# Attention stage of an attention, MoE and FFN kernel: one bias table a head, weighted sums with stationary values in two column halves, and inverse sums spread by GpSimd and turned by TensorE

## The edit

Four things change in the attention.

- The bias table: instead of two tables (256 columns a head for most tiles, 128 for the first of a batch), made on VectorE from mask tables that GpSimd makes, there is one of 288 columns a head, a plain multiple of one distance table in which a masked column holds 2^38. ScalarE makes it for three heads and GpSimd for five. The keys of a tile are laid out anew to fit (own keys first), and the second tile's loads are issued by themselves.
- The weighted sums: the values are the stationary operand (64 columns) and the turned probabilities move (128 columns). The two heads of a pair go to the two halves of the partitions, in turn. The sums come out turned, so they alternate between banks 6 and 7, and `turn_rows` is not needed.
- The inverse sums now lie across the wrong axis. GpSimd spreads each over its head's 64 columns (`inv_row`), TensorE turns that into bank 2 (`turn_inverse`), ScalarE copies it to SBUF (`take_inverse`), and VectorE multiplies the sums with it (`divide`). Bank 2 also takes scores, so the second half of a tile's scores waits for that copy.
- The split of the rows reads SBUF; its rest is taken by GpSimd (`second_rows`). In the first up product the logits come one step later.

```diff
+            def divide(n, slot):
+                dve.wait_ge(s_icol, n + 3)
+                dve.wait_ge(s_pv, n * HP + (HP + 2))
+                dve.wait_ge(s_xrest, n + 1)
+                nc.vector.tensor_tensor(out=x_row[:, slot, :], in0=sums_bank(n)[:, :], in1=inv_col[:, :],
+                                        op=ALU.mult).then_inc(s_xdiv, 1)
...
                 for j in range(-AHEAD, TT * HP):
                     n, hp = divmod(j, HP)
-                    if j >= HP and hp == 0:
-                        dve.wait_ge(s_exp, n * H)
-                        invert_sums(n - 1, (n - 1) % 2)
+                    if j >= 0 and hp == 2:
+                        dve.wait_ge(s_exp, n * H + H)
+                        if n:
+                            dve.wait_ge(s_irow, n)
+                        invert_sums(n, n % 2)
                     if j >= 0 and hp < HP - 1:
                         take(n, n % QT, hp)
-                    if j >= HP and hp == 0:
-                        normalise(n - 1, (n - 1) % 2, 1)
-                    if (j + AHEAD) // HP == 1:
-                        pair_bias((j + AHEAD) % HP)
-                    if j + AHEAD < HP:
-                        pair_bias0(j + AHEAD)
...
                     if j >= HP and hp == HP - 1:
-                        rows_rest(n - 1)
+                        divide(n - 1, (n - 1) % 2)
...
+                for h in range(BY_ACT, H):            # GpSimd, BY_ACT = 3
+                    pool.tensor_scalar(bias[:, h, :], dist[:, :], -SLOPE[h] / SCALE, None, ALU.mult)\
+                        .then_inc(s_pbias, 1)
...
+                        pool.wait_ge(s_inv, n * 2 + 2)
+                        pool.wait_ge(s_iturn, n + 1)
+                        pool.tensor_tensor(
+                            out=inv_row[:, :, :],
+                            in0=exp_inv[:, :].rearrange("p (h a) -> p h a", a=1).to_broadcast([P, H, D]),
+                            in1=ones[:, 0:D].rearrange("p (a d) -> p a d", a=1).to_broadcast([P, H, D]),
+                            op=ALU.mult).then_inc(s_irow, 1)
...
+                def take_inverse(n, src):             # ScalarE
+                    act.wait_ge(s_iturn, n + 2)
+                    act.wait_ge(s_xdiv, n + 2)
+                    nc.scalar.copy(inv_col[:, :], src[:, :]).then_inc(s_icol, 1)
...
+                act.wait_ge(s_tab0, 8)
+                for h in range(BY_ACT):
+                    nc.scalar.activation(bias[:, h, :], dist[:, :], ACT.Copy, scale=-SLOPE[h] / SCALE)\
+                        .then_inc(s_bias, 1)
...
+                            if i >= 2 and h == 2:     # after the third exponential of tile n
+                                take_inverse(n - 2, inverse_bank(0))
...
                 def scores(b, i, two):
                     pe.wait_ge(s_tt, (b * QT + i) * H + (4 * two + 4))
+                    if two:
+                        pe.wait_ge(s_icol, b * QT + i + 1)
...
-                        for a in range(2):
-                            h = 2 * hp + a
-                            for side in range(0 if i else 1, 2):
-                                last = pe.matmul(bank[6][:, h * D:(h + 1) * D], probT[:, hp % 2, a, side, :],
-                                                 v_sb[:, i, side, h * D:(h + 1) * D],
-                                                 start=(side == 0 or i == 0), stop=(side == 1))
+                        for side in range(2 if i else 1):
+                            for a in range(2):
+                                h = 2 * hp + a
+                                last = pe.matmul(sums_bank(i)[a * D:(a + 1) * D, hp * P:(hp + 1) * P],
+                                                 v_sb[:, i, side, h * D:(h + 1) * D], probT[:, hp % 2, a, side, :],
+                                                 start=(side == 0), stop=(side == 1 or i == 0))
                         last.then_inc(s_pv, 1)
+
+                    def turn_inverse(n, dst):
+                        pe.wait_ge(s_irow, n + 1)
+                        for k in range(KT):
+                            last = pe.transpose(dst[:, k * P:(k + 1) * P],
+                                                inv_row[:, 2 * k:2 * k + 2, :].rearrange("p h d -> p (h d)"),
+                                                ident[:, :])
+                        last.then_inc(s_iturn, 1)
...
+                        if hp == 1:
+                            pe.wait_ge(s_tt, (b * QT + i) * H + (H + 8))
+                        if i and hp == 1:
+                            turn_inverse(b * QT + i - 1, inverse_bank(0))
-                        if i and hp == 2:
-                            turn_rows(b * QT + i - 1, (i - 1) % 2)
```

More of the change, by code:

```diff
@@ L17 @@
 NEG = -1.0e9
+FAR = 2.0 ** 38
+COLS = 2 * P + GCOLS
 AHEAD = 3
@@ L91, in attention_moe_ffn @@
         v_sb = sb(att, "v_sb", [P, QT, 2, HD])
-        rel_i = sb(att, "rel_i", [P, P], I32)
-        col_i = sb(att, "col_i", [P, P], I32)
-        rel = sb(att, "rel", [P, P])
+        rel_i = sb(att, "rel_i", [P, COLS], I32)
+        col_i = sb(att, "col_i", [P, P + GCOLS], I32)
+        rel = sb(att, "rel", [P, COLS])
         x_row = sb(att, "x_row", [P, 2, HD])
+        inv_row = sb(att, "inv_row", [P, H, D])
+        inv_col = sb(att, "inv_col", [P, HD])
         neg_max = sb(att, "neg_max", [P, 2, H])
@@ L104, in attention_moe_ffn @@
         probT = sb(band, "probT", [P, 2, 2, 2, P])
[L106 to L115, removed]
+        bias = sb(band, "bias", [P, H, COLS])
+        near = sb(band, "near", [P, COLS])
+        wide = sb(band, "wide", [P, COLS])
+        dist = sb(band, "dist", [P, COLS])
+        glob = sb(band, "glob", [P, GCOLS])
         band.close()
@@ L182, in attention_moe_ffn @@
         s_xn = sem("s_xn")
+        s_irow = sem("s_irow")
+        s_iturn = sem("s_iturn")
+        s_icol = sem("s_icol")
+        s_xdiv = sem("s_xdiv")
+        s_xrest = sem("s_xrest")
         s_xt = sem("s_xt")
@@ L261, in attention_moe_ffn @@
         DIRECT = 2
+        BY_ACT = 3
         def split_of(parts, i):
@@ L268, in raw_of, with sums_bank, inverse_bank @@
             return q_sb[:, i, :, :], k_sb[:, i, :, :]
+        def sums_bank(n):
+            return bank[6 + n % 2]
+        def inverse_bank(n):
+            return bank[1 if n == TT - 1 else 2]
         def path(eng):
@@ L282, in load @@
                 tiles = LOADS[part]
-                keys, blocks = (slice(0, 2 * P), slice(0, 2)) if part else (slice(P, 2 * P), slice(1, 2))
+                keys, blocks = (slice(0, 2 * P), slice(0, 2)) if part else (slice(0, P), slice(0, 1))
                 sp.dma_start(q_sb[:, tiles, :, :], qT[b, :, tiles]).then_inc(s_qk[part], 16)
-                if b or part:
-                    sp.dma_start(k_sb[:, tiles, :, keys], k_band[b, :, tiles, :, keys]).then_inc(s_qk[part], 16)
+                sp.dma_start(k_sb[:, tiles, :, keys], k_band[b, :, tiles, :, keys]).then_inc(s_qk[part], 16)
                 sp.dma_start(v_sb[:, tiles, blocks, :], v_band[b, :, tiles, blocks]).then_inc(s_v[part], 16)
[L290 to L293, removed]
+            for part in range(len(LOADS)):
+                load(0, part)
             sp.dma_start(raw_up[:, :, :].rearrange("p k n -> p (k n)"), w_up[0, 0]).then_inc(s_rup, 16)
@@ L299, in _ @@
                 sp.wait_ge(s_pv, 2 + HALF * HP)
-                load(1, 0)
-                load(1, 1)
+                for part in range(3):
+                    load(1, part)
                 sp.wait_ge(s_pv, 2 + 2 * HALF * HP)
-                load(1, 2)
-                load(1, 3)
+                for part in range(3, len(LOADS)):
+                    load(1, part)
             with sp.Else():
                 sp.wait_ge(s_pv, 2 + QT * HP)
[L307 to L310, removed]
+                for part in range(len(LOADS)):
+                    load(1, part)
             def load_weights(e, j):
@@ L332, in _ @@
         def _(pool):
-            nc.gpsimd.iota(rel_i[:, :], pattern=[[-1, P]], base=0, channel_multiplier=1).then_inc(s_iota, 1)
-            nc.gpsimd.iota(col_i[:, :], pattern=[[1, P]], base=0, channel_multiplier=0).then_inc(s_iota, 1)
-            pool.wait_ge(s_iota, 2)
+            nc.gpsimd.iota(rel_i[:, 0:P], pattern=[[-1, P]], base=0, channel_multiplier=1).then_inc(s_iota, 1)
+            nc.gpsimd.iota(rel_i[:, P:P + GCOLS], pattern=[[-1, GCOLS]], base=0, channel_multiplier=1)\
+                .then_inc(s_iota, 1)
+            nc.gpsimd.iota(rel_i[:, P + GCOLS:COLS], pattern=[[-1, P]], base=P, channel_multiplier=1)\
+                .then_inc(s_iota, 1)
+            nc.gpsimd.iota(col_i[:, 0:P], pattern=[[1, P]], base=0, channel_multiplier=0).then_inc(s_iota, 1)
+            nc.gpsimd.iota(col_i[:, P:P + GCOLS], pattern=[[1, GCOLS]], base=0, channel_multiplier=0)\
+                .then_inc(s_iota, 1)
+            pool.wait_ge(s_iota, 5)
             pool.memset(ones[:, :], 1.0).then_inc(s_ones, 1)
@@ L340, in _ @@
```

(164 more changed lines are left out.)

30 lines of the change are left out of this document (14 added, 16 removed).

## What the kernel has to compute

```python
scores = scale * np.matmul(q, k.transpose(0, 1, 3, 2))
rel = pos[:, None] - pos[None, :]
is_global = pos[None, :] < int(n_global)                 # n_global = 8
is_local = (rel >= 0) & (rel < int(n_local))             # n_local = 96
keep = is_global | is_local
dist = np.where(is_global & ~is_local, float(n_local), np.abs(rel).astype(np.float32))
bias = -slopes[:, None, None] * dist[None, :, :]
scores = np.where(keep, scores + bias[None], -1000000000.0)
a = np.exp(scores - np.max(scores, axis=-1, keepdims=True))
a = a / (np.sum(a, axis=-1, keepdims=True) + 1e-09)
x = np.matmul(a, v)                                      # then MoE(x), then FFN
```

## The kernel as it stood

| | before |
|---|---|
| time, median of 3 runs (us) | 1379.36 (1379.05 to 1381.2) |
| span of the profiled execution (us) | 1381.7 |
| TensorE busy, whole span | 98% |
| attention in the profile (us from the start) | 0 to about 107 |
| busy of 10 us at 80 to 90: PE, VectorE, ScalarE, GpSimd (us) | 10.00, 8.40, 8.63, 4.81 |
| granted TensorE clock at 10 to 20, 20 to 30, 30 to 40, 40 to 110 | 1.00, 0.78, 0.71, 1.00 |

### Profiler output for the unedited kernel

How to read it: one execution, slowest core, us unless ns; L and a number is a source line. 1 busy time by engine, 2 the same in 40 slices (tenths; PEclk the granted TensorE clock), 3 DMA queues, 4 the chain that set the end, 5 groups by cost and what they waited for, 6 DMA issues and landing times.

```text
span 1381.7 us, 21135 instructions
## 1 busy us (share of the span) xinstructions
PE 1360.7 (98%) x7222; PEld 1229.5 (89%) x7222; DVE 878.1 (64%) x1652; ACT 497.8 (36%) x1016; POOL 398.7 (29%) x291
## 2 busy tenths in 40 slices
PE   6999999999999999999999999999999999999999
PEld 5997999999999999999999999999999998888888
DVE  7786777555565655555656655555656578666666
ACT  4783422422333332222333322223333345343332
POOL 3232133322222233322222333322222210233320
PEclk8999999999999999999999999999999999999999
DMA  6321011100000011100000011100000010001102
GB/s 244 119 95 63 1 32 46 47 31 31 32 31 31 30 34 44 45 31 31 31 30 31 31 46 42 35 30 31 31 31 32 31 62 1 31 32 33 44 16 92
DMA packets 18225, 60.72 MB, mean 44 GB/s; under 512 B 2528, under 2 KB 3552, under 8 KB 17120
## 3 DMA queue, kind: packets, MB, share of 16 engines
q1 hardware_dynamic: 17088, 59.52, 12.3%
q10 hardware_dynamic: 1056, 0.28, 0.1%
HBM read 56.64 MB, written 3.15 MB: 43 GB/s over the span
## 4 chain that ended last, share of the span: by engine, by line
PE 95%; DVE 3%; issue 1%; ACT 1%; DMA 0%; POOL 0%; DVEq 0%; ACTq 0%; POOLq 0%
PE bank L1347 15%; PE bank L1346 15%; PE bank L1348 15%; PE bank L1287 14%; PE bank L1290 14%; PE bank L1289 14%; PE bank L1419 3%; PE bank L1404 1%; PE bank L1381 1%; DVE bias L817 0%; PE bank L1238 0%; PE bank L1519 0%; PE bank L1250 0%; DVE bank L991 0%; DVE hid_lo L996 0%
## 5 line engine op out<-in xcount | busy, mean ns | idle before, releaser
L1346 PE MATMUL bank<-w_hi,hid_hi 128*128 128x512 f32 x960 | 374.4, 390 | 1.3 <-DVE hid_lo L996 1.3
L1348 PE MATMUL bank<-w_hi,hid_lo 128*128 128x512 f32 x960 | 373.8, 389 | 0.0
L1347 PE MATMUL bank<-w_lo,hid_hi 128*128 128x512 f32 x960 | 373.7, 389 | 0.0
L1074 DVE SCALAR_TENSOR_TENSOR acc<-bank,prob,acc 128x512 f32<-128x512 f32 x336 | 252.1, 750 | 178.0 <-PE bank L1348 177.6
L394 POOL TENSOR_TENSOR w_lo<-raw_up,w_hi 128x1024 fp32r<-128x1024 f32 x40 | 97.5, 2436 | 801.1 <-ACT w_hi L426 801.1
L1287 PE MATMUL bank<-xT_hi,w_hi 128*128 128x384 f32 x704 | 237.3, 337 | 3.1 <-ACT acc L593 1.2
L1289 PE MATMUL bank<-xT_lo,w_hi 128*128 128x384 f32 x704 | 236.1, 335 | 0.7 <-issue 0.7
L1290 PE MATMUL bank<-xT_hi,w_lo 128*128 128x384 f32 x704 | 236.7, 336 | 0.0
L511 ACT COPY spare<-bank 128x384 f32<-128x384 f32 x72 | 34.5, 479 | 526.9 <-PE bank L1290 526.9
L1346 PEld LDWEIGHTS bank<-w_hi,hid_hi 128*128 128x128 f32 x960 | 180.2, 188 | 37.5 <-issue 1.7
L1348 PEld LDWEIGHTS bank<-w_hi,hid_lo 128*128 128x128 f32 x960 | 180.2, 188 | 37.5
(11 more groups left out here) (134 smaller groups left out, 1601.3 us busy)
## 6 DMA issues: line engine op xcount, KB each, us to landing
raw_up<-w_up SPq DMA_DIRECT2D x40, 512.0 KB, 3.2
raw_dn<-w_down SPq DMA_DIRECT2D x40, 512.0 KB, 3.2
k_sb<-k_band SPq DMA_DIRECT2D x4, 1024.0 KB, 8.5
v_sb<-v_band SPq DMA_DIRECT2D x4, 1024.0 KB, 10.5
y<-acc SPq DMA_DIRECT2D x12, 256.0 KB, 2.0
q_sb<-qT SPq DMA_DIRECT2D x4, 512.0 KB, 6.5
q_sb<-qT SPq DMA_DIRECT2D x4, 256.0 KB, 3.9
k_sb<-k_band SPq DMA_DIRECT2D x2, 512.0 KB, 7.2
```

The lines of the kernel that those rows point to most:

```text
L1074: last = nc.vector.scalar_tensor_tensor(out=acc[:, i, :], in0=y, scalar=share, in1=acc[:, i, :], op0=ALU.mult, op1=ALU.add)
L1346: pe.matmul(dst, hi, w2_hi[:, j % 2, f, :], start=(f == 0), stop=False)
L1347: pe.matmul(dst, hi, w2_lo[:, j % 2, f, :], start=False, stop=False)
L1348: last = pe.matmul(dst, lo, w2_hi[:, j % 2, f, :], start=False, stop=(f == 1))
```

## On the chip

The edit cost 1.2% of the run time.

The changed kernel takes 1398.56 us (median of 4 runs, 1398.1 to 1400.91) and the kernel before, beside it on the same chip, 1380.28 us: the ratio is 1.0125, with an interval of 1.0102 to 1.0147. The prediction was 1377.5 us in a range of 1367 to 1391. Beside the experiments the kernel before took 1378.7 to 1382.1 us where its granted clock over the whole span was 0.998 to 1.000, and 1385.1 to 1389.1 us where it was 0.993 to 0.995, so the experiments are compared with it by ratios and their intervals, and among themselves by medians.

The account below looks back on a forecast made before the run. Only the attention, the first 107 us, could move, bounded by VectorE's tables at the start and TensorE in the steady tiles. The terms -5 + 4 - 2 + 1 = -2 us gave 1377.5 us, range 1367 to 1391.

Parts of the forecast that it names:

- The start: Until the second tile: less table work on VectorE, that tile biased near 20 us instead of 25, a 5 us gain.
- The weighted sums: Steady tiles: a pair of heads takes 0.45 us, not 0.84 to 1.03, if halves overlap; TensorE's share about 6 us.
- The chain of the steady tiles: Ten full tiles: scores wait for ScalarE's inverse-sum copy; 8.5 us with rounding, 7.7 without, some 4 us more.
- The clock: Attention at 20 to 40 us: low clock had cost about 5 us; half returns as another chain sets pace, -2 us.
- strongest counter-case: Attention tiles: longer chain, or lower clock on an idle TensorE; tile over 9 us, time 1390 us; slower had 0.33.
- The tail: Behind the attention: one step more on ScalarE and the turn gone, +1 us.

## Afterwards

### Why the prediction was wrong: a copy late in ScalarE's list held the scores, and the gap it left cost TensorE its clock

The main cause is the place of one copy. In the changed kernel ScalarE copies the turned inverse sums out of bank 2 after the third exponential of a tile, and the second half of that tile's scores, which go to the same bank, wait for it. With that copy moved behind the first exponential and nothing else changed the kernel took 1367.33 us instead of 1398.56, and a tile 6.95 us instead of 10.22. Behind the second exponential it took 1379.90 us, with 8.25 us a tile.

Point by point:

- The start. The prediction took 6.3 us of table work off VectorE, had the second tile biased near 20 us instead of 25, and gained 5 us. The second tile's last copy came at 24.51 us instead of 30.01, a gain of 5.5 us, so the size came as forecast, though by this trace at most 3.8 us of it are the tables'. The fence has the last bias of the second tile and the eight sums that follow, before and then after: the bias ended at 21.16 us instead of 24.92, and the rest was gained behind it, where eight sums took 1.96 us at the lower clock before (granted 0.51) and 0.59 at full clock after (1.00). GpSimd's tables took 0.93 us each and not the 1.25 estimated (607 ns scaled by columns would have been 1.37).

```profile
24.50 0.42 DVE L792 CUSTOM_DVE_ANT_0 score<-bank,bias 128x256 f32<-128x256 f32 x1
25.59 1.96 PE bank L1419 x8
...
20.74 0.42 DVE L848 CUSTOM_DVE_ANT_0 score<-bank,bias 128x256 f32<-128x256 f32 x1
21.62 0.59 PE bank L1456 x8
```

- The weighted sums. The prediction let a pair of heads fall from 0.84 to 1.03 us to 0.45, if the two column halves overlap, and TensorE's share of a tile to about 6 us. Eight matmuls that move 128 columns instead of 64 now take 0.59 us on the chain at full clock (the fence has a turn and sums before, then after). That is about 1.6 times as fast as the mean of 0.84 and 1.03. Three of a tile's four turns of the probabilities take 0.59 us there instead of 0.44, and TensorE's busy time in a tile is 7.02 us. That the two halves overlap was an assumption, and how much of the gain is overlap was not run apart.

```profile
82.38 0.44 PE bank L1404 x4
82.82 0.84 PE bank L1419 x8
...
107.14 0.59 PE bank L1456 x8
107.72 0.59 PE bank L1441 x4
```

- The chain of the steady tiles. The prediction saw that the scores wait for ScalarE's copy. It let a chain through ScalarE's and VectorE's lists set the pace, 8.5 us for a tile with rounding and 7.7 us without, 4 us more over ten tiles, and took TensorE's work to run beside it. The wait was there; the path was another. ScalarE's copy of the last probabilities waits for TensorE's last turn of a tile, the copy of the inverse sums comes one exponential behind it, and TensorE's next scores wait for that, so TensorE's work and the wait add up: 7.02 + 1.72 = 8.74 us in the changed kernel's one tile at full clock (104.4 to 113.1). With the copy behind the second exponential it was 7.02 + 1.24, a tile of 8.25 us. That 8.5 is close to 8.74 is luck in part, for without rounding a tile takes 8.74 us too: ScalarE only waits longer for TensorE's last turn (1.16 us at 112.11 instead of 0.33 at 103.37). With the clock kept up (the wait filled with idle transposes) the ten tiles took 10.8 us more than before (88.42 instead of 77.66), 5.7 of them inside the batches and 5.1 at their turn, where the clock still fell.
- The clock. This is the step that failed. The sum took 2 us back for the clock, because another engine would set the pace, and left the lower clock to its strongest counter-case. In fact TensorE waited for 1.72 us in a tile, then ran for about 3 us at a granted clock of 0.50 (26.5 to 29.5 us), and the scores, sums and turns that lie on the chain took up to 1.8 times as long (eight sums 1.05 us instead of 0.59): over the tile the granted clock was 0.83, and it took 10.22 us. With twelve idle transposes in that wait, and everything else as it was, the clock was 1.00, the tile 8.74 us and the time 1387.39 us. So the clock did not give 2 us back, it took at least 11.2. The 5 us of which they were to be half do show in the runs: a granted clock of 0.78 over 10 us and of 0.71 over the next 10 lacks 2.2 + 2.9 = 5.1 us, and the profiled execution, 1383.79 us with 0.996 over its span, was 4.9 us longer than one of 1378.94 us with 1.000. That half of them would come back was the author's estimate; no run shows it. Nor were the 2 us likely to be there: the sum was added to a median of 1379.36 us, and executions of the kernel before at 1378.7 to 1381.1 us had 0.999 or 1.000. The counter-case, "over 9 us" a tile and 1390 us, was the right one and still too small. The gaps it points to in the kernel before are 0.69, 0.81 and 1.45 us, the last up to 25.59 us, and the granted clock was 0.50 at 26 to 35 us behind them. With a wait of 1.24 us in every tile, as the copy behind the second exponential leaves it, the clock stayed at 1.00.
- The tail. The prediction had +1 us, an estimate without a row behind it, and it was 3.7. From the first up product to the first down product it took 27.4 us instead of 24.3, with a granted clock of 0.66 at 140 to 150 us; with the early copy and the same order of the logits it took 25.4, and the whole tail was 1.8 us longer than before (1275.8 instead of 1274.0). The later logits were not what it cost: put back in their old place in the kernel with the early copy, they gave 1368.56 us against 1367.33, and in the changed kernel 1398.58 against 1398.56. What the 1.8 us are stays open.

Without the late copy the change pays: with the copy early it is 1.2% faster than the kernel before (ratio 0.9883, 0.9834 to 0.9931). The weighted sums are shorter, and a full tile takes 6.95 us instead of 7.77, in which TensorE runs without gaps (busy 6.95 us) at full clock (1.00). What remains open is which share of the gain comes from the tables and which from the weighted sums; they were not run apart.

### What to carry to other kernels

When a PSUM bank gets a second use, the copy that frees it belongs as early in its engine's list as its data allows, and what to check is the whole list ahead of it, not the copy's own 0.57 us: here two exponentials and a copy ahead of it, about 1.6 us of work (0.49, 0.51 and 0.59 us), were worth 31 us of the time, 29 of them over ten tiles. Follow the wait in a circle, too: where the copy itself stands behind work that waits for TensorE, TensorE's work and its wait add up. When a change makes TensorE's work shorter but puts a wait into each round, price the round at both clocks and give each a chance of its own: here 1.72 us a tile brought the lower clock (0.83 over the tile) and 1.24 us did not (1.00). Filling the wait with idle matmuls that end before it does is a quick way to tell the price of the clock from that of the wait.

### What the runs showed of the hardware

- The lower clock came with gaps of 1.72 us in tiles of about 10 us (granted 0.83 to 0.84), and not with gaps of 1.24 us in tiles of 8.25 us, nor with 0.41 us in tiles of 8.74 us (1.00 in both). The step from the second to the third exponential added 0.5 us to the gap and 18.7 us to the time, of which 7.5 are left where the gap is filled (1387.39 - 1379.90). The length of one gap does not settle it: with the copy behind the second exponential one of 1.63 us, at the turn of the batches, left the clock at 1.00.
- It was not the same in every tile or execution: one tile of the changed kernel (104.4 to 113.1 us) kept 1.00 with a gap as long as the others' (1.72 us), and in the changed kernel with the router's logits one step earlier no tile from 84 to 118 us did.
- GpSimd's product of two broadcast operands (128x512, float32) took 1.05 us, and its subtraction of the same size from full operands 1.28 us.
